# Reordering loads, softmax steps and a block transpose in a chunked-attention and two-MLP kernel

## The edit

In the first softmax (tile 0) VectorE's order of maxima, sums and inverses is another, GpSimd adds the 1e-9 for the first two blocks, and TensorE does one filler of four transposes less. In the rest of tile 0 the sum, inverse and scaling of a burst are done one block f later, after that block's g. GpSimd's fifth weight block waits for the first g_lo instead of a step before g. The turn of block 8 (tile 2, kt 0) goes from TensorE and ScalarE to VectorE, in two halves in blocks 0 and 1 of tile 1. At the start of the second phase SyncE issues the loads of the next y after the first round of streamed weights, and all loads of `w_out2` after the second round. `row_sum` and `row_den` get two buffers, and the padding `to_512` shrinks by as much.

```diff
@@ constants, buffers @@
-    PE_TURNS = 2 * KT + 1
+    PE_TURNS = 2 * KT
-        row_sum = sb("row_sum", [P, CH])
-        row_den = sb("row_den", [P, CH])
+        row_sum = sb("row_sum", [P, 2, CH])
+        row_den = sb("row_den", [P, 2, CH])
-        sb("to_512", [P, 48])
+        sb("to_512", [P, 32])
@@ SyncE @@
             store_y(NT - 1, range(KT - 1))
-            for i in range(N1, N1 + RAW):
-                load_weights(i)
             for t in range(NT):
-                if t < NT - 1:
+                if 0 < t < NT - 1:
                     sp.wait_ge(t_split, 7 * (t + 1))
                     load_y(t + 1)
                 for c, q_ in enumerate(STREAMED):
...
                             load_slot(i, STREAMED[(c + 1) % len(STREAMED)])
+                    if t == 0 and c == 0:
+                        sp.wait_ge(t_split, 7)
+                        load_y(1)
                     if t == 0 and c == 1:
+                        for i in range(N1, N1 + RAW):
+                            load_weights(i)
                         store_y(NT - 1, [KT - 1])
                         for i in range(3):
                             sp.wait_ge(y_stored[i], 16 * Y_SLOT.count(i) * NT)
@@ GpSimd @@
+                        if kt < 2:
+                            pool.wait_ge(sum_done, kt + 1)
+                            nc.gpsimd.tensor_scalar(row_den[:, kt % 2], row_sum[:, kt % 2], 1e-9, None, ALU.add)\
+                                .then_inc(den_done, 1)
                         pool.wait_ge(inv_done, kt + 1)
...
                 if i == 4:
-                    pool.wait_ge(rest_done, 1)
+                    pool.wait_ge(g_split, 1)
@@ TensorE @@
-                    if t == 1 and f == 1:
-                        turn(2 * KT, att_ps, probs[:])
...
-                if kt < KT - 1:
+                if kt < 2:
                     keep_busy(att_ps0[kt], 4)
@@ ScalarE @@
-                    if t == 1 and f == 0:
-                        copy_turned_beside(2 * KT)
@@ VectorE, in tile() @@
-                    if not first and not last and f in TURN_AT and not (t == 1 and f == 0):
+                    if not first and not last and f in TURN_AT and (t > 1 or f > 0):
                         turn(t + 1, *TURN_AT[f])
+                    if f == 1 and t == 1:
+                        turn(2, 0, 1)
                     if f == FB - 1 and ahead and not first:
                         turn(t + 2, 0, 0)
+                    if f == 0 and t == 1:
+                        turn(2, 0, 0)
...
                     if first and f == 0:
                         normalise(1, 0, probs[:])
-                    if scored_next:
+                    if scored_next and (not first or f == FB - 1):
                         normalise(*scored_next, probs[:])
+                    if first and f - 1 in bursts:
+                        normalise(t + 1, bursts[f - 1] + 1, probs[:])
@@ VectorE, the first softmax; take_max and take_off are the halves of shift, @@
@@ add_up, row_den and invert those of normalise @@
-            shift(0, 0, att_ps0[0], probs0[0], False, False)
-            for kt in range(KT):
-                if kt < KT - 1:
-                    shift(0, kt + 1, att_ps0[kt + 1], probs0[kt + 1], False, False)
-                normalise(0, kt, probs0[kt])
+            for kt in range(2):
+                take_max(0, kt, att_ps0[kt])
+                take_off(0, kt, att_ps0[kt], probs0[kt])
+            for kt in range(2):
+                add_up(0, kt, probs0[kt])
+                take_max(0, kt + 2, att_ps0[kt + 2])
+                invert(0, kt)
+                take_off(0, kt + 2, att_ps0[kt + 2], probs0[kt + 2])
+            for kt in range(2, KT):
+                add_up(0, kt, probs0[kt])
+                dve.wait_ge(sum_done, kt + 1)
+                nc.vector.tensor_scalar(row_den[:, kt % 2], row_sum[:, kt % 2], 1e-9, None, ALU.add)\
+                    .then_inc(den_done, 1)
+                invert(0, kt)
```

More of the change, by code:

```diff
@@ L952, in _, with take_max, take_off @@
         def _(dve):
[L954 to L960, removed]
-                maxima = row_max[:, kt % 2].rearrange("p (a j) -> p a j", a=2)
[L962 to L967, removed]
+            def take_max(t, kt, ps):
+                dve.wait_ge(scores_ready, KT * t + kt + 1)
+                nc.vector.tensor_reduce(row_max[:, kt % 2].rearrange("p (a j) -> p a j", a=2), scored(ps),
+                                        AX_X, ALU.max).then_inc(max_done, 1)
+            def take_off(t, kt, ps, probs_n):
+                dve.wait_ge(max_done, KT * t + kt + 1)
+                maxima = row_max[:, kt % 2].rearrange("p (a j) -> p a j", a=2)
                 nc.vector.tensor_tensor(probs_n.rearrange("p (j a k) -> p a j k", a=2, k=D), scored(ps),
@@ L970, in shift, with add_up, invert @@
                                         ALU.subtract).then_inc(shifted, 1)
+            def shift(t, kt, probs_n):
+                n = KT * t + kt
+                dve.wait_ge(x_hi_done, n)
+                take_max(t, kt, att_ps)
+                dve.wait_ge(turned, min(n, PE_TURNS))
+                if n > PE_TURNS:
+                    dve.wait_ge(probs_turned, 2 * (n - PE_TURNS))
+                take_off(t, kt, att_ps, probs_n)
+            def add_up(t, kt, probs_n):
+                n = KT * t + kt
+                dve.wait_ge(exp_done, n + 1)
+                nc.vector.tensor_reduce(row_sum[:, kt % 2], groups(probs_n), AX_X, ALU.add)\
+                    .then_inc(sum_done, 1)
+            def invert(t, kt):
+                dve.wait_ge(den_done, KT * t + kt + 1)
+                if t == 0 and kt >= 2:
+                    dve.wait_ge(probs_ready, kt - 1)
+                nc.vector.reciprocal(row_inv[:, kt % 2], row_den[:, kt % 2]).then_inc(inv_done, 1)
             def normalise(t, kt, probs_n):
                 n = KT * t + kt
-                dve.wait_ge(exp_done, n + 1)
-                nc.vector.tensor_reduce(row_sum[:], groups(probs_n), AX_X, ALU.add)\
-                    .then_inc(sum_done, 1)
+                add_up(t, kt, probs_n)
                 dve.wait_ge(sum_done, n + 1)
-                nc.vector.tensor_scalar(row_den[:], row_sum[:], 1e-9, None, ALU.add)\
+                nc.vector.tensor_scalar(row_den[:, kt % 2], row_sum[:, kt % 2], 1e-9, None, ALU.add)\
                     .then_inc(den_done, 1)
[L980 to L987, removed]
+                invert(t, kt)
                 dve.wait_ge(inv_done, n + 1)
@@ L1106, in tile @@
                     if scored_next:
-                        shift(*scored_next, att_ps, probs[:], True, True)
+                        shift(*scored_next, probs[:])
                     k = combo_at(t, f)
@@ L1149, in _ @@
                 split_x(0, kt, 0, att_ps0[kt])
-            shift(1, 0, att_ps, probs[:], True, False)
+            take_max(1, 0, att_ps)
+            dve.wait_ge(turned, KT)
+            take_off(1, 0, att_ps, probs[:])
             tile(0, 0, True, False, True)
```

## The program it belongs to

```
q, k, v: (8, 8, 576, 64) float32, in chunks of 64 positions
scores = q_c @ k_c^T / 8;  scores -= max(scores);  attn = exp(scores)
attn  /= sum(attn) + 1e-9;  x = attn @ v_c              -> (4608, 512)
h = x @ w_in (512 x 2048);  g = max(h,0) + log1p(exp(-|h|));  y = g @ w_out (2048 x 512)
m = max(y @ w1, y @ w2, y @ w3) (512 x 768);  out = m @ w_out2 (768 x 512)
```

## Baseline

| | |
|---|---|
| time, median of 3 | 1394.96 us (1393.47 to 1394.98) |
| profiled execution: own time, span | 1394.33 us, 1392.5 us |
| TensorE busy | 1380.7 us (99%), 9896 matmuls |
| VectorE busy | 956.4 us (69%) |
| ScalarE busy | 734.8 us (53%) |
| GpSimd busy | 91.4 us (7%), nearly all before 100 us |
| granted TensorE clock | 1.00 |
| chain that ended last | PE 94%, DVE 3%, ACT 1%, DMA 1% |

### Its profile

How to read it: one execution, slowest core, us unless ns; L and a number is a source line. 1 busy time by engine, 2 the same in 40 slices (tenths; PEclk the granted TensorE clock), 3 DMA queues, 4 the chain that set the end, 5 groups by cost and what they waited for, 6 DMA issues and landing times.

```text
span 1392.5 us, 25702 instructions
## 1 busy us (share of the span) xinstructions
PE 1380.7 (99%) x9896; PEld 1202.5 (86%) x9896; DVE 956.4 (69%) x1719; ACT 734.8 (53%) x1411; POOL 91.4 (7%) x86
## 2 busy tenths in 40 slices
PE   8999999999999999999999999999999999999999
PEld 6778888888888888888888889999999999999998
DVE  7877888878888878788886666735545464554633
ACT  5557566666666566566665765434334343334432
POOL 6960000000000000000000000200000000000000
PEclk9999999999999999999999999999999999999999
DMA  6522112121222121212110438644636355454532
GB/s 219 161 83 84 66 65 90 48 88 64 78 75 69 62 91 46 102 51 87 66 54 31 151 117 317 233 157 132 196 125 204 128 167 166 152 181 138 167 129 91
DMA packets 89834, 164.74 MB, mean 118 GB/s; under 512 B 9968, under 2 KB 10224, under 8 KB 89712
## 3 DMA queue, kind: packets, MB, share of 16 engines
q1 hardware_dynamic: 89424, 162.57, 35.0%
q10 hardware_dynamic: 288, 0.52, 0.1%
HBM read 127.66 MB, written 35.39 MB: 117 GB/s over the span
## 4 chain that ended last, share of the span: by engine, by line
PE 94%; DVE 3%; ACT 1%; DMA 1%; issue 0%; POOL 0%; POOLq 0%; DVEq 0%; ACTq 0%
PE pair L483 22%; PE pair L484 21%; PE pair L485 21%; PE pair L594 9%; PE pair L597 9%; PE pair L596 9%; PE pair L539 1%; PE pair L501 1%; DVE gsum L1117 1%; DMA res_win<-w_scratch 1%; DVE expo L1112 1%; DVE gsum L1120 0%; DVE row_max L962 0%; DVE row_sum L975 0%; PE pair L637 0%
## 5 line engine op out<-in xcount | busy, mean ns | idle before, releaser
L594 PE MATMUL pair<-t_hi,res_win 128*128 128x256 f32 x882 | 244.0, 277 | 0.8 <-DMA res_win<-w_scratch 0.8
L597 PE MATMUL pair<-t_lo,res_win 128*128 128x256 f32 x882 | 243.8, 276 | 0.0
L596 PE MATMUL pair<-t_hi,res_win 128*128 128x256 f32 x882 | 243.8, 276 | 0.0
L483 PE MATMUL pair<-x_hi,win_hi 128*128 128x512 f32 x576 | 228.8, 397 | 1.1 <-DVE gsum L1120 1.0
L483 PE MATMUL pair<-g_hi,wout_hi 128*128 128x512 f32 x576 | 224.4, 390 | 2.4 <-DVE g_lo L1016 2.4
L485 PE MATMUL pair<-x_lo,win_hi 128*128 128x512 f32 x576 | 224.6, 390 | 0.0
L484 PE MATMUL pair<-x_hi,win_lo 128*128 128x512 f32 x576 | 224.5, 390 | 0.0
L485 PE MATMUL pair<-g_lo,wout_hi 128*128 128x512 f32 x576 | 224.1, 389 | 0.0
L484 PE MATMUL pair<-g_hi,wout_lo 128*128 128x512 f32 x576 | 224.1, 389 | 0.0
L773 ACT CAST g_hi<-gsum 128x512 fp32r<-128x512 f32 x144 | 89.5, 621 | 234.3 <-DVE gsum L1120 229.7
L594 PEld LDWEIGHTS pair<-t_hi,res_win 128*128 128x128 f32 x882 | 165.6, 188 | 1.4 <-issue 0.9
(11 more groups left out here) (122 smaller groups left out, 2308.0 us busy)
## 6 DMA issues: line engine op xcount, KB each, us to landing
res_win<-w_scratch SPq DMA_DIRECT2D x273, 256.0 KB, 3.4
w_scratch<-combo SPq DMA_DIRECT2D x63, 256.0 KB, 2.0
y_scratch<-stage SPq DMA_DIRECT2D x36, 256.0 KB, 2.4
y_raw<-y_scratch SPq DMA_DIRECT2D x36, 256.0 KB, 4.2
out_dram<-stage SPq DMA_DIRECT2D x35, 256.0 KB, 2.0
q_sb<-q_dram SPq DMA_DIRECT2D x34, 256.0 KB, 3.2
v_sb<-v_dram SPq DMA_DIRECT2D x34, 256.0 KB, 3.2
k_sb<-k_dram SPq DMA_DIRECT2D x32, 256.0 KB, 3.8
```

What stands on the lines that cost most here:

```text
L483: pe.matmul(ps, w_hi, x_hi_, start=start, stop=False)
L594: pe.matmul(ps, hi, t_hi[:, i, kt], start=opens and kt == 0, stop=False, skip_group_check=True)
L596: pe.matmul(ps, lo, t_hi[:, i, kt], start=False, stop=False, skip_group_check=True)
L597: mm = pe.matmul(ps, hi, t_lo[:, i, kt], start=False, stop=kt == 1, skip_group_check=True)
```

## Forecast, written ahead of the run

TensorE, busy for 1380.7 of 1392.5 us, was taken to bound the kernel. The terms -2.0 -0.6 -0.8 -0.4 +3.3 +2.4 summed to +1.9 us, forecasting 1396.8 us, 8 times in 10 between 1394.0 and 1399.2.

## Measured

Change in run time: +0.58%.

The changed kernel takes 1403.81 us (median of 12; 1397.07 to 1407.07) against 1394.97 us (median of 12; 1393.42 to 1397.51): ratio 1.0058, 95% interval 1.0044 to 1.0072. It is slower by 8.8 us, and its executions spread over 10 us where those of before spread over 4. The mean granted clock of TensorE goes with the time, though not closely. In the two fastest of the 12, 1397.07 and 1397.65 us, it was 1.000; in the other ten, 1401.4 to 1407.1 us, it was 0.993 to 0.998, and the slowest of all, 1407.07 us, had 0.998. The profiled execution is the 1397.07 one, so its page shows the kernel at full clock; there is no trace of one of the other ten.

The account below looks back on a forecast made before the run.

Parts of the forecast that it names:

- the change can only remove or add idle time of TensorE: Whole kernel: TensorE is the bound, so only its idle time and the work in its queue can change; sum +1.9 us.
- VectorE's half turn behind a copy that waits for a store: Tile 1: second half turn stands behind the copy of y block 3, ends near 128.4, wanted at 125.1; +3.3 us.
- SyncE held behind the loads that wait for GpSimd's splits: Second phase start: SyncE held until about 890.5, so loads for block 8 come at 893.4, wanted at 891; +2.4 us.
- The 0.8 us wait for streamed weights gone: Streamed weights: seven transfers no longer stand ahead of them, so the wait goes; -0.8 us.
- 2.0 us gained in tile 0 from the softmax behind the next softplus: Tile 0: softmax sums behind the next softplus and GpSimd's later fourth block remove g_lo and gsum stalls; -2.0 us.
- 0.6 us from the first softmax: First softmax: row maxima move ahead of the inverse and one filler of four transposes goes; -0.6 us.
- TensorE's turn taken out, 0.4 us: Tile 1: TensorE no longer does its turn, which takes about 0.4 us; -0.4 us.

## Looking back

### Why the prediction was wrong

It forecast 1396.8 us, no measurable change, and 1403.8 was measured. The main cause is three new stalls of TensorE, of 2.5 to 3.0 us, and what came with them: they add 2.8 us at full clock, and in ten of twelve executions TensorE's clock was lower as well. With all three undone the kernel was back at 0.9994 of the time before (0.9982 to 1.0005). The forecast added up waits and work, and for that its sum was near: +1.9 us, where the two executions at full clock took 1397.1 and 1397.7 us, 2.1 and 2.7 us over the median before.

The step that failed is the first: "the change can only remove or add idle time of TensorE" and work in its queue. It puts the clock at nothing, but an idle TensorE also lost its clock. No wait had been over 0.9 us after the start. With the new stalls the mean clock was 0.993 to 0.998 in ten of twelve executions, and the traces of four variants, each with one or two of these stalls left, show what this is: stretches of 3.4 or 6.8 us at 1.2 GHz, in a long stall or right behind one. With dummy matmuls in the three stalls, and nothing sooner, no execution fell below 0.999. With all three parts undone none did either.

How much of the 8.8 us the clock took is known only roughly. Over the twelve executions its mean was 0.9962, which would be 5.3 us if every half-clock stretch had been full of work. That is an upper bound. A stretch of 3.4 us cost 1.5 us in tile 1 but only 0.8 us in tile 0, where a later wait of 0.6 us was gone, and the stretch of 6.8 us lay in part in the stall itself. With the turn alone put back, the trace has a stretch in tile 0 and the one of 6.8 us; from its stages they cost an estimated 2.5 us, where the mean clock of 0.996 would give 5.6 us.

The Trainium skill, "TensorE: Matmul & The Clock Gate", "What's actually happening", says that a gate passes half the clock's pulses or all of them, according to how busy TensorE has recently been. By that rule, the traces agree: with the load order alone put back the granted clock was 0.51 over 3.5 us behind a 2.8 us stall and 1.00 on both sides. But the same stall passed at 1.00 in the profile of the changed kernel.

The terms, one by one:

- VectorE's half turn behind a copy that waits for a store, forecast as a new stall of 3.3 us in tile 1: right in size. It was 3.0 us, and the tile took 2.6 us more. Some of this is luck: the half turn ended at 126.75 us and TensorE was ready at 123.9, where 128.4 and 125.1 had been forecast, so both ends were over a us too late. As the only one of the three stalls it made the kernel slower by 0.18% (0.08 to 0.27).
- SyncE held behind the loads that wait for GpSimd's splits, forecast as 2.4 us: right at full clock (2.9 us in two waits). But it varies: with the turn alone put back it was 5.3 us, with the scaling alone put back 3.7 us, and 6.8 and 3.4 us at half clock stood in or behind it. In these two traces the first load of `w_out2` reached GpSimd 5.1 and 4.2 us after its issue, not 3.2, and SyncE's issues behind GpSimd's splits were held longer. With this order undone alone the ratio fell from 1.0058 to 1.0026, by the medians the most of the three.
- The 0.8 us wait for streamed weights gone: right.
- 2.0 us gained in tile 0 from the softmax behind the next softplus: wrong. The g_lo waits of 2.4 us did go, but TensorE's turn of the first burst then waited 2.8 us for the scaling, and a later one 0.6 us. The tile gained 0.8 us, and with the scaling put back in place it took the same 97.22 us, so the gain isn't shown to come from the move. (GpSimd's delayed block, the fourth in the forecast's words, is its fifth.) The forecast asked who was relieved by the move and didn't ask who consumes what is moved: the transpose two blocks later, ahead of a product in TensorE's queue.
- 0.6 us from the first softmax: it was 0.5 us, by the start of the first logarithm.
- TensorE's turn taken out, 0.4 us: inside the tile's 2.6 us, in line with a 3.0 us stall.

The 2.8 us between the spans at full clock and at most 5.3 us by the clock are the parts of the 8.8 us that have a number. The dummy matmuls gained some 2.5 us (ratio 1.0040, with an interval that overlaps the changed kernel's), which agrees better with the smaller cost that the traces show. Then some 3 us stay open, as the changed kernel was profiled only at full clock. Two things in the traces of variants could fill them, the longer waits for the streamed weights and a slower pace of single tiles (below). They may also be behind the spread at full clock: on one chip executions of the kernel before took 1394.1 to 1400.5 us at clock 1.000.

### What to carry to other kernels

Where TensorE is 99% busy, a stall of 2.5 to 3 us costs its length and, where half clock follows, another 0.8 to 1.5 us here. With one such stall nine of ten executions had a mean clock below 1.000, without it three of ten. No wait of up to 0.9 us had half clock behind it in a trace. A longer one that can't be removed can be filled with work that TensorE throws away, which kept the clock up. A mean clock times the span gives only an upper bound for what the clock cost: go by the stages of a trace. Look at the clock and time of every execution, because the one that is profiled may be at full clock when most aren't. When work is moved off the critical engine, follow the moved result to its consumer's place in the queue, and list what the instructions behind it in the new queue were waiting for.

### What the runs showed that was not expected

- The half-clock stretches lasted 3.4 us (five of them) or 6.8 us (one, at the 5.3 us stall), in four traces, and each began in a stall of 2.8 us or more or within some 1.5 us of its end. Not every such stall had one. Waits of up to 0.9 us had none in any trace here, but three of ten executions without a long stall had a mean clock of 0.999, and none of those was profiled.
- A slower pace at full clock. In single tiles of the second phase TensorE does some 4% less in the same time, and the tile takes 60.5 to 60.9 us, not 59.4. This stands in all four traces taken on one of the two chips, that of the kernel with all three parts undone among them, and in neither trace taken on the other, nor in the first two profiles. The same windows in the kernel with all three undone, and then in the changed kernel:

```profile
1040.00:1050.00 10.00, 10.00 (x87) 10.00 (x86) 4.98 (x13) 3.61 (x11) 0.00 (x0) 1.00 0.54 182
1050.00:1060.00 10.00, 10.00 (x87) 10.00 (x86) 5.81 (x13) 3.71 (x11) 0.00 (x0) 1.00 0.58 187
```

```profile
1040.00:1050.00 10.00, 10.00 (x90) 10.00 (x89) 4.38 (x11) 3.48 (x10) 0.00 (x0) 1.00 0.41 134
1050.00:1060.00 10.00, 10.00 (x91) 10.00 (x90) 5.60 (x13) 4.53 (x12) 0.00 (x0) 1.00 0.67 210
```

87 matmuls against 90 and 91 at the same granted clock, with weight loads back to back in both. Such tiles, with neighbours of 59.8 us, cost 1.9 us in one execution and 3.0 us in the other three. What starts and ends them was not found, nor whether they belong to the chip; the kernel before took 1396.16 us on that chip and 1394.34 us on the other, but it was not profiled beside the variants.
